# Token mixer and gated net: where the weights are split, and the order of the first additions

### What does this kernel compute?

```python
# attention: per batch and head, a gated outer-product state
state = f[:, :, t, :, None] * state + einsum('bhd,bhe->bhde', k[:, :, t], v[:, :, t])   # f = sigmoid(f_logit)
y[:, :, t] = einsum('bhd,bhde->bhe', q[:, :, t], state)
...
# token mixer, on x = y laid out [4, 768, 384]
theta = x @ w_theta
yr = einsum('ts,bsd->btd', w_tok_r, x * cos(theta))
yi = einsum('ts,bsd->btd', w_tok_i, x * sin(theta))
u = x + yr + yi
x2 = u + maximum(u @ w_ch, 0)
...
# gated net, on x2
h = maximum(x2 @ w_in, 0);  u, v = h[..., :512], h[..., 512:]
v_n = (v - mean(v)) / sqrt(var(v) + 1e-6)
v_s = einsum('ts,bsd->btd', w_spatial, v_n) + b_spatial[None, :, None]
out = (u * v_s) @ w_out
```

### What does the change do?

Four things are changed together. (1) The gated net's spatial and output weights are loaded in three transfers straight into `w_raw`, during the last batch of the mixer, after the residual's load; ScalarE splits all six parts after the split of the last u, VectorE splits four between the last channel additions and two in the gated net. The staging buffers are gone. (2) At the seam from attention, ScalarE splits the first mixing weights before it loads the table of the sines; VectorE splits them there too, and takes the first angles after the pipeline. (3) The second half of the first x is split after z of step 1, and the second mixing weights before it. (4) VectorE makes the first channel addition before z's low part and the reduction of the turns, and the first two additions of the mixing before the next batch's reduction.

```diff
+WC_LOADS = 3
...
-            def first_angles(p, b):
+            def first_weights(p, b):
                 if last_pair(p):
-                    m["first_angles"]()
-
-            pipeline(dve, [(sums, 2), (scores_out(0), 3), (scores_out(1), 3), (first_x, 3), (top_to_flag, 3), (first_angles, 3),
+                    m["first_weights"]()
+
+            pipeline(dve, [(sums, 2), (scores_out(0), 3), (scores_out(1), 3), (first_x, 3), (top_to_flag, 3), (first_weights, 3),
...
+class SpatialWeights:
...
+    def __init__(self, nc, ctx, w_hi, w_lo, w_raw):
+        self.w_hi, self.w_lo, self.w_raw = w_hi, w_lo, w_raw
+        self.raw_in = [ctx.enter_context(nc.semaphore(f"c_raw_in{i}")) for i in range(WC_LOADS)]
+        self.hi_done = ctx.enter_context(nc.semaphore("c_whi_done"))
+        self.lo_done = ctx.enter_context(nc.semaphore("c_wlo_done"))
+
+    def up(self, act, n):
+        cols = slice(n * PART, (n + 1) * PART)
+        act.wait_ge(self.raw_in[n * WC_LOADS // WC_PARTS], 16)
+        split_hi(act, self.w_hi[:, cols], self.w_raw[:, cols]).then_inc(self.hi_done, 1)
+
+    def down(self, dve, n):
+        cols = slice(n * PART, (n + 1) * PART)
+        dve.wait_ge(self.hi_done, n + 1)
+        split_lo(dve, self.w_lo[:, cols], self.w_raw[:, cols], self.w_hi[:, cols]).then_inc(self.lo_done, 1)
+
+    def wait_for(self, eng, cols):
+        eng.wait_ge(self.hi_done, -(-cols // PART))
+        eng.wait_ge(self.lo_done, -(-cols // PART))
...
+            def load_w_c(b):
+                if last_batch(b):
+
+                    sp.wait_ge(mix_used.h, mix_used.at(b, 4))
+                    for i in range(WC_LOADS):
+                        at, n = i * WC_COLS // WC_LOADS, WC_COLS // WC_LOADS
+                        sp.dma_start(part(w_raw, at, n), part(wC, W_IN_COLS + at, n)).then_inc(spatial.raw_in[i], 16)
...
                 batches(sp, [(load(0), 0)] + [(store(g), 2) for g in range(3)] + [(load(1), 0), (load_x2, 1)]
                         + [(store(g), 2) for g in range(3, GROUPS)]
-                        + [(load_residual, 1), (load_w_in, 1)], 2, 1)
+                        + [(load_residual, 1), (load_w_in, 1), (load_w_c, 1)], 2, 1)
...
+            def w_c_up(n):
+                def f(b):
+                    if last_batch(b):
+                        spatial.up(act, n)
+                return f
...
             def first_turns():
+                weights_up(0)(FIRST)
                 act.preload_act_table(ACT.Sin)
-                weights_up(0)(FIRST)
                 xn_out(0)(FIRST)
                 to_turns(0)(FIRST)
...
+                weights_up(1)(FIRST)
                 xn_out(2)(FIRST)
-                x_hi(1)(FIRST)
-                weights_up(1)(FIRST)
+
+                def second_half(b):
+                    if first(b):
+                        x_hi(1)(b)
+
                 for at in stored:
                     act.wait_ge(*at)
                 batches(act, [
-                    (z_up(1), 1), (to_turns(2), 1), (u_up(0), 2), (u_up(1), 2), (trigs(2), 1), (xn_out(3), 1), (weights_up(2), 1), (w_in_up(0), 1),
+                    (z_up(1), 1), (second_half, 1), (to_turns(2), 1), (u_up(0), 2), (u_up(1), 2)] + [(w_c_up(n), 2) for n in range(WC_PARTS)] + [(trigs(2), 1), (xn_out(3), 1), (weights_up(2), 1), (w_in_up(0), 1),
                     (z_up(2), 1), (to_turns(3), 1), (trigs(3), 1), (xn_out(4), 1), (weights_up(3), 1), (w_in_up(1), 1),
                     (z_up(3), 1), (to_turns(4), 1), (trigs(4), 1), (xn_out(5), 1), (x_hi(0), 0), (weights_up(4), 1), (w_in_up(2), 1),
...
+            def w_c_down(n):
+                def f(b):
+                    if last_batch(b):
+                        spatial.down(dve, n)
+                return f
...
-            def first_angles():
+            def first_weights():
                 weights_down(0)(FIRST)
+
+            def first_z():
                 reduce(0)(FIRST)
-
-            def first_z():
                 multiply(0)(FIRST)
                 z_down(0)(FIRST)
...
-                x_lo(1)(FIRST)
                 weights_down(1)(FIRST)
+
+                def second_half(b):
+                    if first(b):
+                        x_lo(1)(b)
+
                 batches(dve, [
-                    (z_down(1), 1), (reduce(2), 1), (u_down(0), 2), (u_down(1), 2), (multiply(2), 1), (weights_down(2), 1), (w_in_down(0), 1),
-                    (z_down(2), 1), (reduce(3), 1), (add_channel(0), 2), (multiply(3), 1), (add_channel(1), 2),
+                    (z_down(1), 1), (second_half, 1), (reduce(2), 1), (u_down(0), 2), (u_down(1), 2), (multiply(2), 1), (weights_down(2), 1), (w_in_down(0), 1),
+                    (add_channel(0), 2), (z_down(2), 1), (reduce(3), 1), (multiply(3), 1), (add_channel(1), 2), (w_c_down(0), 2),
                     (weights_down(3), 1), (w_in_down(1), 1),
-                    (z_down(3), 1), (reduce(4), 1), (add_channel(2), 2), (multiply(4), 1), (add_channel(3), 2), (x_lo(0), 0),
+                    (z_down(3), 1), (reduce(4), 1), (add_channel(2), 2), (w_c_down(1), 2), (multiply(4), 1), (add_channel(3), 2), (w_c_down(2), 2), (x_lo(0), 0),
                     (weights_down(4), 1), (w_in_down(2), 1),
-                    (z_down(4), 1), (reduce(5), 1), (add_channel(4), 2), (multiply(5), 1), (add_channel(5), 2), (weights_down(5), 1), (w_in_down(3), 1),
+                    (z_down(4), 1), (reduce(5), 1), (add_channel(4), 2), (w_c_down(3), 2), (multiply(5), 1), (add_channel(5), 2), (weights_down(5), 1), (w_in_down(3), 1),
                     (z_down(5), 1), (reduce(0), 0), (multiply(0), 0),
-                    (z_down(0), 0), (reduce(1), 0), (x2_down, 1), (add_mix(0), 1), (add_mix(1), 1), (multiply(1), 0), (add_mix(2), 1),
+                    (z_down(0), 0), (add_mix(0), 1), (add_mix(1), 1), (reduce(1), 0), (x2_down, 1), (multiply(1), 0), (add_mix(2), 1),
                     (add_mix(3), 1), (x_lo(1), 0), (weights_down(1), 0), (add_mix(4), 1), (add_mix(5), 1), (weights_down(6), 1)], 2, 1)
...
-            for n in range(WC_PARTS):
-                if n >= STAGES:
-                    sp.wait_ge(whi_done, n - STAGES + 1)
-                    sp.wait_ge(wlo_done, n - STAGES + 1)
-                sp.dma_start(stage[n % STAGES][:, :], part(wC, W_IN_COLS + n * PART, PART)).then_inc(w_in[n % STAGES], 16)
...
-            def w_up(n):
-                def f(b):
-                    if first(b):
-                        act.wait_ge(w_in[n % STAGES], 16 * (n // STAGES + 1))
-                        split_hi(act, part(w_hi, n * PART, PART), stage[n % STAGES][:, :]).then_inc(whi_done, 1)
...
             batches(act, [
                 (v_out(0), 1), (v_out(1), 1), (deviation(0), 1),
-                (v_out(2), 1), (deviation(1), 1), (vn_up(0), 1), (w_up(0), 1),
+                (v_out(2), 1), (deviation(1), 1), (vn_up(0), 1),
                 (v_out(3), 1), (deviation(2), 1), (vn_up(1), 1),
-                (v_out(4), 1), (deviation(3), 1), (vn_up(2), 1), (w_up(1), 1),
+                (v_out(4), 1), (deviation(3), 1), (vn_up(2), 1),
                 (v_out(5), 1), (deviation(4), 1), (vn_up(3), 1), (u_out(0), 1), (deviation(5), 1), (vn_up(4), 1),
-                (u_out(1), 1), (w_up(2), 1), (vn_up(5), 1), (u_out(2), 1), (u_out(3), 1), (w_up(3), 1),
-                (u_out(4), 1), (w_up(4), 1), (u_out(5), 1), (u_out(6), 1), (u_out(7), 1),
-                (y_out, 2), (x_hi, 0), (w_up(5), 1), (gate_up, 1)], 2)
+                (u_out(1), 1), (vn_up(5), 1), (u_out(2), 1), (u_out(3), 1),
+                (u_out(4), 1), (u_out(5), 1), (u_out(6), 1), (u_out(7), 1),
+                (y_out, 2), (x_hi, 0), (gate_up, 1)], 2)
...
             def w_down(n):
                 def f(b):
                     if first(b):
-                        dve.wait_ge(whi_done, n + 1)
-                        split_lo(dve, part(w_lo, n * PART, PART), stage[n % STAGES][:, :], part(w_hi, n * PART, PART))\
-                            .then_inc(wlo_done, 1)
+                        spatial_weights.down(dve, n)
                 return f
             batches(dve, [
                 (moments(0), 1), (moments(1), 1), (normalise(0), 1),
-                (moments(2), 1), (normalise(1), 1), (vn_down(0), 1), (w_down(0), 1),
+                (moments(2), 1), (normalise(1), 1), (vn_down(0), 1), (w_down(4), 1),
                 (moments(3), 1), (normalise(2), 1), (vn_down(1), 1),
-                (moments(4), 1), (normalise(3), 1), (vn_down(2), 1), (w_down(1), 1),
+                (moments(4), 1), (normalise(3), 1), (vn_down(2), 1), (w_down(5), 1),
                 (moments(5), 1), (normalise(4), 1), (vn_down(3), 1), (normalise(5), 1), (vn_down(4), 1), (vn_down(5), 1),
-                (w_down(2), 1), (w_down(3), 1), (w_down(4), 1), (x_lo, 0), (w_down(5), 1), (gates, 1)], 2)
+                (x_lo, 0), (gates, 1)], 2)
...
-        STAGE_AT = VN_AT + ST * FH
```

(42 more changed lines are left out.)

### Where does the old version spend its time?

One profiled execution on the slowest core, in us unless ns is written; L12 is line 12 of the kernel. 1 busy time (PEld: TensorE's weight loads), 2 busy tenths in 40 slices (PEclk: granted clock), 3 DMA queues, 4 the chain that ended last, 5 costly groups with the idle time before them and its releaser, 6 DMA issues.

```text
span 609.7 us, 11888 instructions
## 1 busy us (share of the span) xinstructions
PE 577.4 (95%) x4226; PEld 555.4 (91%) x4226; DVE 365.9 (60%) x614; ACT 289.9 (48%) x509; POOL 35.6 (6%) x66
## 2 busy tenths in 40 slices
PE   0899999899998999999999997999999999999997
PEld 0888888899998999999999996999999999989997
DVE  7899999577684458446755575657055704570240
ACT  5799999655564245324623245325222523153112
POOL 3232333000000000000000000000000000000000
PEclk9899999999999999999999998999999999999999
DMA  7879899286101130221033045400130011001102
GB/s 195 207 236 261 257 263 299 68 277 222 32 8 42 71 105 21 73 71 47 13 117 105 29 154 153 133 1 0 53 104 1 0 39 39 0 2 39 40 1 80
DMA packets 31545, 58.74 MB, mean 96 GB/s; under 512 B 3728, under 2 KB 23184, under 8 KB 31504
## 3 DMA queue, kind: packets, MB, share of 16 engines
q1 hardware_dynamic: 31504, 58.21, 31.0%
HBM read 44.04 MB, written 14.16 MB: 95 GB/s over the span
## 4 chain that ended last, share of the span: by engine, by line
PE 65%; DVE 4%; issue 2%; ACT 1%; DMA 1%; DVEq 0%; ACTq 0%; SPq 0%
PE gate_ps L1073 17%; PE ringc L1073 11%; PE small_ps L1073 10%; PE theta_bank L1073 9%; PE mix_ps L1492 6%; PE mix_ps L1497 6%; PE mix_ps L1493 6%; PE mix_ps L1073 2%; PE small_ps L1456 1%; DVE stats L2031 1%; DVE w_lo L78 1%; DMA wc_stage<-in_wC_dram 1%; ACT w_hi L73 0%; DVE z_lo L78 0%; ACT v L1882 0%
## 5 line engine op out<-in xcount | busy, mean ns | idle before, releaser
L1492 PE MATMUL mix_ps<-w_hi,z_hi 128*128 128x384 f32 x288 | 98.8, 343 | 1.0 <-DVE u L1648 0.8
L1493 PE MATMUL mix_ps<-w_lo,z_hi 128*128 128x384 f32 x288 | 96.7, 336 | 0.0
L1497 PE MATMUL mix_ps<-w_hi,z_lo 128*128 128x384 f32 x288 | 73.6, 337 | 0.0
L1073 PE MATMUL gate_ps<-w_hi 128*128 128x384 f32 x192 | 65.2, 340 | 3.9 <-issue 3.9
L1073 PE MATMUL gate_ps<-w_lo,w_hi 128*128 128x384 f32 x192 | 65.1, 339 | 0.0
L1073 PE MATMUL gate_ps<-w_hi,w_lo 128*128 128x384 f32 x192 | 65.0, 339 | 0.0
L1492 PEld LDWEIGHTS mix_ps<-w_hi,z_hi 128*128 128x128 f32 x288 | 54.1, 188 | 1.7 <-DVE u L1648 1.1
L73 ACT ACTIVATE g_hi<-gate 128x384 fp32r<-128x384 f32 x32 | 16.9, 527 | 78.7 <-DVE gate L2081 78.7
L1493 PEld LDWEIGHTS mix_ps<-w_lo,z_hi 128*128 128x128 f32 x288 | 54.2, 188 | 0.0
L2077 DVE TENSOR_TENSOR gate<-gate_ps,b_all 128x384 f32<-128x384 f32 x32 | 17.8, 557 | 59.8 <-PE gate_ps L1073 59.7
L1497 PEld LDWEIGHTS mix_ps<-w_hi,z_lo 128*128 128x128 f32 x288 | 51.8, 188 | 0.4 <-DVE z_lo L78 0.4
(11 more groups left out here) (163 smaller groups left out, 1416.7 us busy)
## 6 DMA issues: line engine op xcount, KB each, us to landing
f_raw<-in_fT_dram SPq DMA_DIRECT2D x32, 144.0 KB, 3.5
k_raw<-in_kT_dram SPq DMA_DIRECT2D x32, 144.0 KB, 3.1
q_raw<-in_qT_dram SPq DMA_DIRECT2D x32, 144.0 KB, 3.5
v_raw<-in_vC_dram SPq DMA_DIRECT2D x16, 288.0 KB, 4.3
xT<-y_sb SPq DMA_DIRECT2D x32, 144.0 KB, 3.5
xt<-xT SPq DMA_DIRECT2D x8, 576.0 KB, 4.1
w_raw<-in_wB_dram SPq DMA_DIRECT2D x6, 768.0 KB, 5.8
u<-xT SPq DMA_DIRECT2D x8, 576.0 KB, 5.1
```

Source lines behind the costliest of these rows:

```text
L1073: done = pe.matmul(out, a, b, start=(first and n == 0), stop=(last and n == len(terms) - 1))
L1492: pe.matmul(out, z, w_hi[:, weights_of[r]], start=(s == 0 and r == 0), stop=False)
L1493: pe.matmul(out, z, w_lo[:, weights_of[r]], start=False, stop=False)
L1497: last = pe.matmul(out, part(z_lo[i], r * DMODEL + d * 128, 128), w_hi[:, weights_of[r]], start=False, stop=(s == ST - 1 and r == 1))
```

### How long did it take before?

| | |
|---|---|
| time, median of 3 runs | 615.28 us (615.19 to 618.15) |
| profiled execution: its own time, span | 611.62 us, 609.7 us |
| TensorE busy (PE) | 577.4 us, 95% |
| VectorE busy (DVE) | 365.9 us, 60% |
| ScalarE busy (ACT) | 289.9 us, 48% |
| mean granted TensorE clock | 0.991 |
| chain that ended last, share of PE | 65% |
| HBM traffic | 44.04 MB read, 14.16 MB written |

### Faster or slower?

New time over old: 0.9919, so faster.

| | before | after |
|---|---|---|
| time, median | 614.75 us (6 runs) | 608.89 us (6 runs, 608.3 to 610.18) |
| ratio, 95% interval | | 0.9919 (0.9896 to 0.9942) |
| profiled execution: time, span | 611.62, 609.7 us | 608.3, 606.4 us |
| TensorE, VectorE, ScalarE busy | 577.4, 365.9, 289.9 us | 576.7, 365.8, 289.9 us |

The kernel is 0.8% faster, 5.0 us by the ratio and 5.9 us by the medians. That is inside the forecast range and less than the 8.8 us of its sum. Busy times hardly move, so all of the gain is waiting and clock.

A forecast was written before the change was run, and what follows sets the result against it. TensorE was taken to bound the kernel (577.4 us busy of 609.7), leaving only waits and slow clock to win: 5.7 + 2.6 + 0.5 = 8.8 us of 615.3 gives 606.5, rounded up to 606.8 us, range 603.8 to 611.8.

The forecast's parts named there:

- The spatial weights: At the gated net's first spatial product: TensorE's 3.9 us wait and 1.8 us of slow clock go, 5.7 us together.
- VectorE's first channel addition: In the mixer: TensorE's wait for the first channel addition goes, 1.8 us.
- The first two additions of the mixing: In the mixer: TensorE's wait for u goes, 0.8 us.
- The seam from attention: At the seam: last state sums no longer stand behind the first angles; 0.5 us counted of a 1.6 us wait.
- The way to a slower time: Last batch: weights slow the residual 5 us or more, TensorE idles 3 to 5 us, 616 us; chance of slower 0.06.

### Why the direction was right and the gain smaller than the sum

The main cause of the gain is the gated net's weights. They are now fetched and split before the gated net needs them. With their new load and splits alone, the kernel took 606.17 us, a ratio of 0.9879, and in the trace 6.6 us less than before. The new orders of VectorE's additions then cost 2.2 us and the new order at the seam from attention gave 0.8, in the trace: 6.6 - 2.2 + 0.8 = 5.2 us, where the ratio of the whole change, 0.9919, is 5.0 us. The forecast added four gains to 8.8 us. Two of them, 2.6 us of the sum, turned into a cost of 2.2 us. The time still lies in the forecast's range because the largest gain came out 0.9 us higher and the range was wide enough; that the number held is in part luck.

- **The spatial weights, forecast at 5.7 us: right, slightly low.** TensorE's wait of 3.9 us and the slow clock behind it went. The stretch from the gated net's first product (v) to the first spatial product fell from 39.2 to 34.8 us, 4.4 us, and the rest from 226.2 to 224.0, 2.2 us. The terms had been 3.9 and 1.8. The clock was at half rate (0.50) from 379.2 us, where the wait ended, and the forecast counted from 380 on, which leaves out 0.4 us; and a wait costs more than the profile lists for it (see below).
- **VectorE's first channel addition moved ahead of the reduction of the turns (the angles for the next sines), forecast at 1.8 us: wrong.** This is the step that failed. The wait it aimed at did go, but the forecast counted only what the addition releases, not what stands behind it. Ahead of the reduction, the addition makes VectorE idle until TensorE has the first channel group (3.35 us in one batch); the sines wait for VectorE, and ScalarE's copy of the next transposed x, which stands behind the sines, frees its bank late. TensorE waited 3.3 us in four places instead. With that addition alone put back, these waits fell to 0.2 us and the mixer was 1.3 us shorter. With that copy moved ahead of the sines instead, the mixer was 4.1 us shorter than in the changed kernel and the whole took 603.68 us, a ratio of 0.9855.
- **The first two additions of the mixing (they make u), moved ahead of the next batch's reduction, forecast at 0.8 us: wrong.** TensorE still waited 0.7 us for u, now for the third group, whose addition stood behind a product that waits for the sines. Putting the two additions back shortened the mixer by 0.8 us, and by 0.4 us where the copy had been moved. With that copy moved, putting the third and fourth ahead of that product as well removed the wait and gave 0.5 us.
- **The seam from attention, where weights are now split earlier and the first angles later, forecast at 0.5 us: right.** With its old order put back, the two stretches behind were 0.3 and 0.5 us longer. In place of the wait of 1.6 us came one of 1.4 us for a copy; removing that one too gave nothing, since 1.4 us gained before the first mixing product were lost after it.
- **The way to a slower time, given little weight: a true mechanism, rightly judged not to happen.** It was that the weights' transfers slow the residual's, on which VectorE's split of x2 now hangs. Queued behind the residual, the 3.1 MB of weights did not hold it up: it landed in 5.1 us (median of its two transfers) where it had taken 5.6, and the split was done 2.1 us before TensorE's first v product. Queued ahead of it, they did: it took 10.5 us, VectorE waited 12.8 us, TensorE 5.0 us, and the kernel took 616.0 us. That is the forecast's time for this case only by chance: the kernel before took 613.2 us beside it, and the ratio, 1.0053, makes 618.5 us of the forecast's 615.3.

Moving the copy gave 4.1 us where the listed waits that went were 3.1. The starts of TensorE's products account for most of it: the three waits lengthened their stretches by 1.5, 1.2 and 1.1 us where 1.2, 0.9 and 0.9 are listed, and 0.3 us lay in a step of the first batch without a listed wait. What delayed that step is open.

### What carries over to other kernels?

An engine with a fixed list of stages pays for an early stage with everything behind it: before a stage is moved forward, ask what its last operand waits for, and follow the stages that it pushes back through the other engines to the bank or buffer they free. Cheap copies that free a bank belong ahead of long chains that wait for another engine. A wait that the profile names is worth its time only if nothing else on the same chain ends just behind it, so the length of the whole stretch, not the list of waits, says what was won. The list also leaves out some 0.2 to 0.3 us of each wait here.

### What did the runs show of the hardware?

- Two waits near 4 to 5 us of TensorE went with a slow clock: it fell to the lower of its two levels while TensorE still waited (0.54 from 377 to 380 us in the wait of 3.9 us; 0.50 from 346 to 348 us in that of 5.0 us) and stayed there for the first products behind (0.50 from 379.2 to 384 us, and from 348 to 351 us). Removing the first brought 2.2 us beyond the stretch with the wait. Waits of 0.9 to 1.8 us in the mixer left the clock at 1.00.
- Attention took 106.0 to 108.5 us to the first theta product in 14 profiles, with the same code up to its last microseconds; one and the same kernel took 108.1 and 107.6 us. That is as large as most effects studied here. The difference between the kernels is there before the code that differs. It is not the clock: the profile with 106.0 us has a stretch at the lower level in attention (0.56 from 23 to 26 us) and the one with 108.5 has none. What sets it stays open.
- While the three transfers of the weights followed the residual's, the queue moved some 400 GB/s, and in the changed kernel all six parts were split by ScalarE in one run of 5.8 us while TensorE did the channel product.
